# Token mixing of all batches first, and the second MLPs' second layer as seven block products in place of eight

**Profile.** How to read it: one execution, slowest core, us unless ns; L and a number is a source line. 1 busy time by engine, 2 the same in 40 slices (tenths; PEclk the granted TensorE clock), 3 DMA queues, 4 the chain that set the end, 5 groups by cost and what they waited for, 6 DMA issues and landing times.

```text
span 893.0 us, 14632 instructions
## 1 busy us (share of the span) xinstructions
PE 881.4 (99%) x5428; PEld 852.8 (96%) x5428; DVE 451.8 (51%) x1075; ACT 302.7 (34%) x794; POOL 193.1 (22%) x327
## 2 busy tenths in 40 slices
PE   9999999999999999999999999999999999999998
PEld 6888999999998999999999999999999999999998
DVE  6678887569777478785442254321422242214221
ACT  2764554325554235553233332211221122112111
POOL 3845343024331034330113312000200020002000
PEclk9999999999999999999999999999999999999999
DMA  9904220040220312200063011000100010000000
GB/s 261 359 27 108 61 60 28 1 121 28 61 61 28 90 31 88 61 1 28 1 234 102 28 54 54 1 27 26 53 0 26 26 53 0 26 26 0 0 27 26
DMA packets 14488, 51.22 MB, mean 57 GB/s; under 512 B 1424, under 2 KB 5648, under 8 KB 12496
## 3 DMA queue, kind: packets, MB, share of 16 engines
q1 hardware_dynamic: 13856, 47.35, 16.8%
q0 software_dynamic: 576, 3.15, 0.9%
HBM read 41.07 MB, written 9.44 MB: 57 GB/s over the span
## 4 chain that ended last, share of the span: by engine, by line
PE 93%; DVE 4%; ACT 2%; issue 1%; POOL 0%; DVEq 0%
PE bank L1345 13%; PE bank L1347 13%; PE bank L1346 13%; PE pair L1345 12%; PE pair L1346 12%; PE pair L1347 12%; PE pair L1363 3%; PE bank L1382 3%; PE bank L1391 2%; PE pair L1372 2%; PE bank L1387 1%; PE pair L1359 1%; PE bank L1540 1%; PE bank L1352 1%; PE bank L1493 1%
## 5 line engine op out<-in xcount | busy, mean ns | idle before, releaser
L1197 DVE SCALAR_TENSOR_TENSOR hl<-bank,hh 128x384 fp32r<-128x384 f32 x192 | 107.0, 557 | 327.3 <-ACT hh L766 327.3
L766 ACT ACTIVATE hh<-bank 128x384 fp32r<-128x384 f32 x192 | 94.3, 491 | 359.6 <-PE bank L1347 359.3
L1345 PE MATMUL bank<-nh,w1h 128*128 128x384 f32 x288 | 101.8, 353 | 0.2 <-DVE nl L1154 0.2
L1345 PE MATMUL pair<-w2h,hh 128*128 128x384 f32 x288 | 101.3, 352 | 0.0
L1345 PE MATMUL bank<-u2h,w3h 128*128 128x384 f32 x288 | 96.9, 337 | 0.9 <-DVE u2l L1301 0.9
L1345 PE MATMUL pair<-w4h,hh 128*128 128x384 f32 x288 | 97.2, 338 | 0.0
L1346 PE MATMUL pair<-w4l,hh 128*128 128x384 f32 x288 | 97.0, 337 | 0.0
L1346 PE MATMUL pair<-w2l,hh 128*128 128x384 f32 x288 | 96.9, 337 | 0.0
L1347 PE MATMUL pair<-w2h,hl 128*128 128x384 f32 x288 | 96.9, 336 | 0.0
L1347 PE MATMUL bank<-nh,w1l 128*128 128x384 f32 x288 | 96.8, 336 | 0.0
L1346 PE MATMUL bank<-nl,w1h 128*128 128x384 f32 x288 | 96.7, 336 | 0.0
(11 more groups left out here) (203 smaller groups left out, 1857.7 us busy)
## 6 DMA issues: line engine op xcount, KB each, us to landing
qkap<-qka SPq DMA_DIRECT2D x15, 1011.5 KB, 6.6
vt<-v SPq DMA_DIRECT2D x16, 288.0 KB, 7.7
raw_a<-w_ch SPq DMA_DIRECT2D x6, 768.0 KB, 9.8
mid<-u SPq DMA_DIRECT2D x8, 576.0 KB, 2.8
raw_b<-w_ch SPq DMA_DIRECT2D x6, 768.0 KB, 6.2
out<-u SPq DMA_DIRECT2D x8, 576.0 KB, 2.8
xr<-mid SPq DMA_DIRECT2D x7, 576.0 KB, 3.9
raw_t<-w_tok SPq DMA_DIRECT2D x2, 768.0 KB, 4.8
```

The lines of the kernel that those rows point to most:

```text
L766: act.activation(hh[:, s % 4, :], bank[s % 2][:, 0:HALF], ACT.Relu).then_inc(s_hhi, 1)
L1197: dve.scalar_tensor_tensor(out=hl[:, s % 4, :], in0=bank[s % 2][:, 0:HALF], scalar=0.0, in1=hh[:, s % 4, :].bitcast(F32), op0=ALU.max, op1 ...
L1345: pe.matmul(out_ap, wh, rh, start=first, stop=False)
```

**Old kernel.**

- median of three runs: 893.77 us (893.48 to 894.79)
- the profiled execution, its time and its span: 894.79 us, 893.0 us
- TensorE matmul busy: 881.4 us, 99%
- VectorE busy: 451.8 us, 51%
- ScalarE busy: 302.7 us, 34%
- GpSimd busy: 193.1 us, 22%
- DMA, mean over the span: 57 GB/s, 51.22 MB
- chain that ended last: TensorE 93%, VectorE 4%, ScalarE 2%

**Task.**

```python
def _moe2_ref(x, w_tok1, w_tok2, w_ch1, w_ch2) -> np.ndarray:
    xt = x.transpose(0, 2, 1)
    h = np.maximum(xt @ w_tok1, 0.0) @ w_tok2      # 768 -> 256 -> 768
    u = x + h.transpose(0, 2, 1)
    h2 = np.maximum(u @ w_ch1, 0.0) @ w_ch2        # 384 -> 1536 -> 384
    return (u + h2).astype(np.float32)
```

**Patch.** Four things are changed together.

- The second phase has no loop any more: the token mixing of all four batches comes first. The split result (u2h, u2l) of batches 0 to 2 is stored to DRAM (`spill`) and loaded again before the second MLP of that batch; batch 3 goes first and stays.
- The second layer's output is transposed: 128 channels by 384 tokens, and the weights are the stationary operand. Its 3 blocks of channels by 2 halves of the tokens are accumulated over pairs of hidden tiles. Channel blocks 0 and 1 are computed by Winograd's form of Strassen's algorithm: seven products in place of eight. Channel block 2 stays at four (D0, D1). So 11 products of three matmuls stand in place of 12.
- The sums of the weights are made once (`w4_sum`, GpSimd, then split as slots 0 to 8). The differences of the hidden blocks T1 to T4 are made on VectorE for each pair, and split.
- Products with S2, S4 and S3 need banks that others hold; their operands T2, T3 and B22 are kept for three pairs, and the products follow after the third (`kept_products`). After every three pairs 13 operations of VectorE (`added`) add the banks into `sumt` and `run`.

The token mixing, TensorE's order, and what was there before:

```diff
-                for s in range(MLP + 2):
-                    if s == NF:
-                        pe.wait_ge(s_ulo, b * NC + NC)
-                    if s < MLP:
-                        mlp_in(b + B, s, w3h, w3l, u2h, u2l).then_inc(s_hp, 1)
-                    if s in (1, 2, 3):
-                        turn(s + 2)
-                    if s >= 2:
-                        if s == 2:
-                            pe.wait_ge(s_half, b * NC + NC)
-                        mlp_out(b + B, s - 2, w4h, w4l, s_fin, b * NC + FIN_PRIMED)
-
-            with pe.Fori(0, B) as b:
-                phase_b(b)
...
+                if b + 1 < B:
+                    token_sums(b + 1, 0)
+                else:
+                    layer1(0, 0, 0)
+                for t in range(3, NC):
+                    turn(b, t)
+                if b + 1 < B:
+                    token_sums(b + 1, 1)
```

On ScalarE the splits of the w4 slots stand after batch 2's splits of u2 (slots 0 to 3) and after batch 3's (slots 4 to 8); on GpSimd their low parts after the u2 sums of the same batches:

```diff
+                for i in {2: range(4), 3: range(4, 9)}.get(b, ()):
+                    w4_hi(i)
```

More of the change, by code:

```diff
@@ L201, in program @@
     zl = sb("zl", [P, 2, DM], o, F32R); o += 2 * DM * 4
+    u2 = sb("u2", [P, NC, DM], o); o += XB
+    assert o <= 4 * MB
+    o, HB = o_w12, HALF * 4
+    u2h = [u2h, sb("u2h1", [P, KT, S], o, F32R)]; o += XB
+    u2l = [u2l, sb("u2l1", [P, KT, S], o, F32R)]; o += XB
+    kept_h, kept_l, kept_s = [], [], []
+    for i in range(3):
+        kept_h.append(sb(f"kept_h{i}", [P, 3, HALF], o, F32R)); o += 3 * HB
+        kept_l.append(sb(f"kept_l{i}", [P, 3, HALF], o, F32R))
+        kept_s.append(sb(f"kept_s{i}", [P, 3, HALF], o)); o += 3 * HB
+    one_h = sb("one_h", [P, 2, 3, HALF], o, F32R); o += 6 * HB
+    one_l = sb("one_l", [P, 2, 3, HALF], o, F32R); o += 6 * HB
+    raw_h = sb("raw_h", [P, 4, HALF], o); o += 4 * HB
+    t1h_ = sb("t1h_", [P, HALF], o, F32R); o += HB
+    t1l_ = sb("t1l_", [P, HALF], o, F32R)
+    t1s = sb("t1s", [P, HALF], o); o += HB
     assert o <= 4 * MB
@@ L218, in program @@
     s_const, s_const2, s_mid, s_out = map(sem, ["const_loaded", "flip_col_loaded", "mid_stored", "out_stored"])
[L219 removed]
+    s_xr = [sem(f"xr_loaded{i}") for i in range(4)]
     s_qka = [sem(f"qka_loaded{i}") for i in range(4)]
@@ L260, in program @@
     w3_v = w2_ch1.rearrange("(k p) n -> p k n", p=P)
-    w4_v = w2_ch2.rearrange("(k p) n -> p k n", p=P)
+    w4_v = w2_ch2.rearrange("(q f p) (d n) -> f d p q n", p=P, f=2, n=P)
     FG = SPLIT_W // DM
     weights = []
[L264 to L271, removed]
+    for k in range(KT):
+        weights.append((w1_v[:, k], raw_a[k], w1h[:, k], w1l[:, k], 1))
+    for g in range(NF // FG):
+        rows = slice(g * FG, (g + 1) * FG)
+        weights.append((w2_v[:, rows], raw_a[3 + g], w2h[:, rows], w2l[:, rows], FG))
+    for k in range(KT):
+        weights.append((w3_v[:, k], raw_b[k], w3h[:, k], w3l[:, k], 1))
+    NA, NW3 = 6, 3
     weights.append((w_tok1.rearrange("(k p) n -> p k n", p=P), raw_t[0], t1h[:, :], t1l[:, :], NC))
     weights.append((w_tok2.rearrange("(k p) n -> p k n", p=P), raw_t[1], t2h[:, :], t2l[:, :], 2))
-    NB_ = NW4 + 2
+    NB_ = NW3 + 2
     def shaped(item):
@@ L372, in x2_loaded @@
     def x2_loaded(b, half):
-        return un[:, :, :] if isinstance(b, int) and b + half == 0 else xr[:, 3 * half:3 * half + 3, :]
+        return un[:, :, :] if b + half == 0 else xr[b % 2][:, 3 * half:3 * half + 3, :]
     def bad_sum(a):
@@ L410, in program, with split_of, sum_buffer, block_part @@
     with nc.Block() as block:
[L412 to L416, removed]
+        def split_of(i, which):
+            if i in (T2, T3):
+                return (kept_s, kept_h, kept_l)[which][i - T2]
+            return ((t1s, t1h_, t1l_) if i == T1 else (t4s, t4h, t4l))[which]
+        def sum_buffer(p, i, which):
+            return split_of(i, which)[:, p % 3, :] if i in (T2, T3) else split_of(i, which)[:, :]
+        def block_part(n, p, i, low):
+            if i == B22:
+                return (kept_l if low else kept_h)[2][:, p % 3, :]
+            return (one_l if low else one_h)[:, p % 2, i, :]
+        def pair_number(n, p):
+            return n * NP + p
+        def half_number(n, p):
+            return n * 2 + p // 3
         def taken(eng):
@@ L451, in load_x2, with load_w4, spill_u2, store_out @@
                     sp.wait_ge(s_unT, NC * B)
-                sp.dma_start(x2_loaded(b, half), mid[b, :, half * 3 * DM:(half + 1) * 3 * DM]).then_inc(s_xr[half], 16)
+                sp.dma_start(x2_loaded(b, half), mid[b, :, half * 3 * DM:(half + 1) * 3 * DM]).then_inc(s_xr[2 * (b % 2) + half], 16)
+            def load_w4():
+                sp.wait_ge(s_mid, MID_PRIMED + 32 * B)
+                sp.wait_ge(s_wlo, 2 * (NA + NB_))
+                for slot, f, d in ((A11, 0, 0), (A12, 1, 0), (S1, 0, 1), (A22, 1, 1), (D0, 0, 2), (D1, 1, 2)):
+                    sp.dma_start(wcs[:, slot, :, :], w4_v[f, d]).then_inc(s_w4, 16)
+            def spill_u2(b, half):
+                sp.wait_ge(s_ulo, b * NC + 3 * half + 3)
+                cols = slice(half * HALF, (half + 1) * HALF)
+                for i, part in enumerate((u2h[0], u2l[0])):
+                    sp.dma_start(spill[b, i, :, :, cols], part[:, :, cols].bitcast(F32)).then_inc(s_spill[half], 16)
+            def store_out(n):
+                for d, added in ((2, 4), (0, 10), (1, 13)):
+                    sp.wait_ge(s_evd, 13 * (2 * n + 1) + added)
+                    sp.dma_start(out[ORDER[n], :, d, :], sumt[:, d, :]).then_inc(s_out, 16)
             def recurrence(b):
@@ L528, in _ @@
             store_mid(B - 1, 1)
-            for b in range(1, B):
+            for half in range(2):
+                load_x2(1, half)
+            load_w4()
+            for b in range(B - 1):
+                for half in range(2 if b + 2 < B else 0):
+                    load_x2(b + 2, half)
                 for half in range(2):
[L531 to L534, removed]
+                    spill_u2(b, half)
+            for n in range(B):
+                store_out(n)
+            sp.wait_ge(s_out, 48 * B)
         @block.gpsimd
@@ L625, in _, with load_u2, w4_sum, w4_lo @@
                     prep_q(a + 1, 0, 1)
-            for i in range(2 * NW4):
+            for i in range(2 * NW3):
                 weight_lo(2 * NA + i)
-            with pool.Fori(0, B) as b:
+            def load_u2(n):
+                if n == 1:
+                    pool.wait_ge(s_lp, 1)
+                else:
+                    pool.wait_ge(s_lp, 24 * (n - 1))
+                    pool.wait_ge(s_res, 6 * (n - 1))
+                for half in range(2):
+                    pool.wait_ge(s_spill[half], 32 * (B - 1))
+                for i, part in enumerate((u2h[n % 2], u2l[n % 2])):
+                    pool.dma_start(part[:, :, :], spill[ORDER[n], i].bitcast(F32R)).then_inc(s_u2in[n % 2], 16)
+            def w4_sum(slot, first, second, op):
+                if slot == S3:
+                    pool.wait_ge(s_w4, 96)
+                else:
+                    pool.wait_ge(s_ws, (S1, S2, S4).index(slot) + 1)
+                pool.tensor_tensor(wcs[:, slot, :, :], wcs[:, first, :, :], wcs[:, second, :, :], op).then_inc(s_ws, 1)
+            def w4_lo(i):
+                pool.wait_ge(s_wch, i + 1)
+                pool.tensor_tensor(wcl[:, i, :, :], wcs[:, i, :, :], wch[:, i, :, :].bitcast(F32), ALU.subtract
+                                   ).then_inc(s_wcl, 1)
+            for b in range(B):
                 for t in range(NC):
                     pool.wait_ge(s_half, b * NC + t + 1)
-                    pool.tensor_tensor(u2[:, t, :], u2[:, t, :], x2l[:, t, :].bitcast(F32), ALU.add
+                    pool.tensor_tensor(u2[:, t, :], u2[:, t, :], x2l[b % 2][:, t, :].bitcast(F32), ALU.add
                                        ).then_inc(s_u2, 1)
+                if b == 1:
+                    w4_sum(S3, A11, S1, ALU.subtract)
+                    w4_sum(S1, S1, A22, ALU.add)
+                    w4_sum(S2, S1, A11, ALU.subtract)
+                    w4_sum(S4, A12, S2, ALU.subtract)
+                for i in {2: range(4), 3: range(4, 9)}.get(b, ()):
+                    w4_lo(i)
+            for n in range(1, B):
+                load_u2(n)
         @block.scalar
@@ L788, in _ @@
                     s = h // 2
-                    if b == B - 1 and h % 6 == 4 and 0 < h // 6 <= NW4:
+                    if b == B - 1 and h % 6 == 4 and 0 < h // 6 <= NW3:
                         for half in range(2):
@@ L808, in split_x2, with split_z, w4_hi @@
                 cols = slice(half * 3, half * 3 + 3)
[L809 to L815, removed]
+                act.wait_ge(s_xr[2 * (b % 2) + half], b // 2 * 16 + 16)
+                if b >= 2:
+                    act.wait_ge(s_u2, NC * (b - 1))
+                act.activation(x2h[b % 2][:, cols, :], x2_loaded(b, half), ACT.Copy).then_inc(s_x2hi, 1)
+            def split_z(b, i):
+                act.wait_ge(s_zp, b * 2 + i + 1)
```

(199 more changed lines are left out.)

131 lines of the change are left out of this document (67 added, 64 removed).

**Effect.** The edit cost 4.4% of the run time.

The changed kernel takes 933.46 us (median of four runs, 933.33 to 933.51) against 894.28 us for the kernel before in the same comparison: 1.0438 times, 95% interval 1.042 to 1.0456. It is slower, by 39 us. The profiled execution's span is 931.6 us against 893.0.

A forecast was written before the change was run, and what follows sets the result against it. TensorE was taken to bound the second MLPs. 893.8 us less 12.4 for matmuls removed, plus 45 for chains of waits and 7 for w4 splits, gave 933 us, 916 to 947 in 8 of 10 cases; slower 0.91.

The forecast's parts named there:

- The main cause: Second MLPs: the order of waits in chains of small operations idles TensorE 5.7 us per three pairs, eight times: 45 us.
- The saving: Second layer: block products remove one of twelve products, 72 matmuls at 0.172 us, 12.4 us of TensorE.
- The waits per three pairs: Second MLPs: TensorE's idle time in each group of three pairs of hidden tiles, 5.7 us, eight times.
- the next pair's relu behind the first pair's differences: First pair's last hidden block to next pair's first relu: 4.5 us against 3.1 us of matmuls, 1.4 us idle.
- the same in the second pair: Second pair: the same chain starts when the products before it end, 0.9 us.
- the third pair's last low part: Third pair's products wait for it, queued behind T1, which waits for preceding products: two VectorE operations, 1.4 us.
- the low parts of T1 to T4: Low parts of the hidden-block differences, per three pairs: they come 0.7 us late.
- the additions that free a bank: Per three pairs: seven additions must free a bank before the second kept product, 1.2 us.
- 0.55 us for every operation: VectorE's added work: 0.55 us per operation (ScalarE 0.51), about 29 us of VectorE in 36 us of TensorE.
- The w4 splits ahead of z and of the first hidden blocks: Splits ahead of the last mixing batch's z and the first hidden blocks cost 3.5 us each: 7 us.
- Spills and reloads have slack: Spills and reloads have slack; the sum gave them no time.
- The opposite case: Chains hide behind the next matmuls and the whole saving is kept: 881 us; any faster result was given 0.07.

**Why the prediction was right, and where its terms were off.**

The forecast was 933 us, the measurement 933.46. The main cause was forecast, chains of small operations in front of TensorE. The sum agrees better than its terms do, and that is luck.

- **The main cause.** The block products take 72 matmuls (12.4 us) off TensorE and put a chain of small operations with single buffers in front of it: T1 to T4, the differences of the hidden blocks, and their splits. With twelve plain products in their place and all else of the change kept, the kernel took 902.44 us, 31.0 us less than with the seven, and with 12.4 us more of matmuls. So the chains cost about 43 us with all that hangs on them; 45 was forecast. Most hangs on one point: T1 and T4 have one buffer each, so VectorE and ScalarE stand idle until the products of the pair before have ended. With a second set of buffers alone the kernel took 905.2 us, 28.3 us less.
- **The saving** (72 matmuls at 0.172 us): the trace has 72 fewer, and unhindered ones start 0.172 to 0.174 us apart. It held. Even with the second buffers 905.2 us is not below the 902.44 of plain products: a wait of 0.95 us in each group of three pairs, the longer start, and the end of the kernel use it up.
- **The waits per three pairs**, forecast at 1.4 us (the next pair's relu behind the first pair's differences), 0.9 (the same in the second pair) and 1.4 (the third pair's last low part), then 0.7 for the low parts of T1 to T4 and 1.2 for the additions that free a bank. That adds up to 5.6 us, not to the 5.7 that was written. Measured between starts of matmuls, the late start of the second one behind each wait included: 1.2, 0.7, 1.45, about 0.15 (a matmul on T4 that starts 0.22 us after the last and 0.28 before the next), and 0.8 or 1.8 by turns; whole groups lose 4.4 and 5.4 us. So each chain was where it was forecast, and the term was too large, 45 us against about 39 (four times 4.4 and four times 5.4). What was mis-sized most is VectorE's rate. I took 0.55 us for every operation; operations that do not need the one in front started 0.47 us apart, and additions that wait for the one in front 0.66. That made the chains of differences shorter and the additions of every second group longer. With the additions freed of waiting for each other the kernel took 929.25 us, 4.2 us less.
- **The w4 splits ahead of z and of the first hidden blocks**, forecast at 3.5 us each. In the trace the first cost 1.44 us there and 0.66 more on GpSimd's u2 (whose low parts of w4 stood in front), the second 3.13 us: 5.2 us against 7. A wait for relu of 1.95 us in the next pair is the first group's chain, 1.0 us longer than in the others, and the low parts of w4 seem to have made the difference: while GpSimd wrote them, three low parts of hidden blocks took VectorE 1.96 to 2.20 us each in place of 0.55, and the low part of the pair's last hidden block began 1.06 us after its high part had been written (605.47 and 606.53 us). With plain products the same three operations were as slow, but no wait came, as no chain stood behind them. This is read from the traces; no run changed it alone.
- **What the sum had not:** two stretches of 3.4 us at a granted clock of 0.5, which is 1.2 GHz. The first began 1.0 us after TensorE had come back from being idle for 3.1 us, the second 1.2 us after it had come back from 1.95 us. In the two, 20 matmuls started 0.32 us apart in place of 0.17, which is 2.9 us. With plain products there was neither the idle time of 1.95 us nor the second stretch. There were also waits for GpSimd's u2 in the token mixing, 2.5 us more, and 0.9 us more at the end (5.0 us from the start of the last matmul to the end of the span, 4.1 before). Against them stand the 0.9 us of waits of the kernel before, which went. These terms, about 5 us, and the 1.0 us of the first group made up for the 6 us too much of the chains and the 2 us too much of the splits.
- **Spills and reloads have slack:** right. TensorE waits for none, and with plain products it was busy 100.00 of 100.00 us while they ran.

The opposite case, 881 us with every chain hidden, did not come even with the second buffers, which gave 905.2 us.

The page "TensorE: Matmul & The Clock Gate" of the Trainium skill (section "Step-by-step: what each phase is for") says that weight loads are pulled ahead of the matmuls in flight, so that the next tile's weights load while this tile's matmul runs. The trace agrees: in the stream matmuls start 0.17 us apart, though one load takes 0.19. The rows also show what is lost when a wait breaks the stream. The second matmul after a wait starts 0.28 us behind the first, 0.11 more than usual. And a wait is booked only from the end of the matmul in front, 0.34 us after its start, so a booked wait of 1.19 us moves the next start by 1.35 us, and costs 1.46 with the late second one.

**What to carry to other kernels.**

Where TensorE is full, a scheme that trades matmuls for elementwise work must be priced by the chain from the last matmul's result to the next matmul that needs it, with every buffer that the chain writes; shares of busy time (VectorE 64%, ScalarE 43%) say nothing of it. Look for an engine that is idle ahead of a chain's first link, waiting for a buffer: a second set of buffers there was worth 28 us with no operation saved, while moving up the operation that the profile named as the releaser was worth none. A wait's name is the last link, not the cause.

**What the runs showed of the hardware.**

VectorE's operations of 128x384 in float32 last 0.55 us in the rows, but how far apart they start depends on what they wait for. Six additions to different tiles without waits between them: 0.47 us each. Additions that each wait for the semaphore of the one in front: 0.66 us. With a third operation between the two, a difference that needs an earlier result starts 0.47 us after the last one, too. The kernel after, group by line and shape in 600 to 932 us (count | busy, mean ns), the residual's additions:
```profile
L1542 DVE TENSOR_TENSOR sumt<-sumt,u2l 128x384 f32<-128x384 f32 x24 | 11.6, 549 | 0.0
```
and additions that wait for each other, in its chain that ended last (start us, us):
```profile
921.00 0.57 DVE sumt L1538
921.66 0.56 DVE sumt L1538
922.32 0.56 DVE sumt L1538
922.98 0.56 DVE sumt L1538
```
24 operations of 0.549 us that are busy for 11.6 us together overlap: 11.6 / 24 is 0.48. So a wait for the operation directly in front costs 0.19 us. Taking five such waits in a row away in every second group brought these additions to 0.47 us apart and made the kernel 4.2 us faster.

The page "VectorE: DVE Perf Modes" of the Trainium skill (section "The DRAIN you can't avoid") reports that eight copies took the same time with a semaphore after each of them as with one after the last alone. The trace agrees for the updates: each of the additions here updates a semaphore, and those that wait for none of them start 0.47 us apart. The 0.19 us is the price of the wait.

VectorE and GpSimd are not always independent. Two pairs of rows of the kernel after, each with GpSimd's row first (its times are rough):
```profile
579.99 7.23 POOL L727 TENSOR_TENSOR wcl<-wcs,wch 128x768 fp32r<-128x768 f32 x4 [2.75 <-ACT wch L938]
585.52 0.56 DVE L1463 TENSOR_TENSOR u<-pair,x2h 128x384 f32<-128x384 f32 x1 [1.98 <-PE pair L1576]
...
596.14 9.58 POOL L727 TENSOR_TENSOR wcl<-wcs,wch 128x768 fp32r<-128x768 f32 x5 [2.69 <-ACT wch L938]
599.96 6.18 DVE L1492 TENSOR_TENSOR one_l<-raw_h,one_h 128x384 fp32r<-128x384 f32 x3 [3.87 <-ACT one_h L973]
```
Beside the same kind of GpSimd work, an operation of VectorE that reads one input from PSUM took 0.56 us, and three with both inputs in SBUF took 6.18 us together in place of 1.5. The traces with plain products and with second buffers show the same three slow operations (6.20 us with plain products).
